# Attention steps regrouped over four PSUM banks, with a shorter magnitude guard and Newton step

**Profile.** The page is one execution under the profiler, slowest core; times in us unless marked ns, Lnnn a source line. Parts: engine busy times, 40 slices in busy tenths (PEclk is TensorE's granted clock), DMA queues, the critical chain, the costliest instruction groups (busy, mean ns, idle before and its releaser), DMA issues.

```text
span 2346.5 us, 38102 instructions
## 1 busy us (share of the span) xinstructions
PE 2239.0 (95%) x13723; PEld 2083.5 (89%) x13723; DVE 1763.4 (75%) x3093; ACT 994.9 (42%) x1677; POOL 505.1 (22%) x331
## 2 busy tenths in 40 slices
PE   3799999999999989999999999999999999999999
PEld 2799999999999879999998899899898899999998
DVE  7898888888873777777677777676777777776775
ACT  3455555555554433334433334333343333343332
POOL 0000000000000323233222233232332233332232
PEclk9799999999999999999999999999999999999999
DMA  4211111111112131111111121111011211111111
GB/s 128 71 34 51 50 49 49 49 49 49 49 38 96 41 108 55 46 36 54 54 54 54 62 100 55 54 54 54 27 54 55 81 54 34 48 54 54 54 54 28
DMA packets 70736, 131.42 MB, mean 56 GB/s; under 512 B 5512, under 2 KB 36488, under 8 KB 70536
## 3 DMA queue, kind: packets, MB, share of 16 engines
q1 hardware_dynamic: 70536, 129.14, 17.1%
HBM read 114.96 MB, written 14.16 MB: 55 GB/s over the span
## 4 chain that ended last, share of the span: by engine, by line
PE 63%; DVE 15%; issue 12%; ACT 6%; POOL 3%; DMA 0%; DVEq 0%; SPq 0%; POOLq 0%; ACTq 0%
PE bank L1473 10%; PE bank L1474 10%; PE bank L1475 10%; PE bank L1618 8%; PE bank L1620 8%; PE bank L1619 8%; PE bank L1459 2%; POOL h_l L581 2%; PE bank L1460 2%; PE bank L1464 1%; DVE tmp L897 1%; POOL w_l L567 1%; ACT ubuf L668 1%; ACT ubuf L670 1%; PE bank L1454 1%
## 5 line engine op out<-in xcount | busy, mean ns | idle before, releaser
L1618 PE MATMUL bank<-w_h,h_h 128*128 128x384 f32 x1536 | 516.4, 336 | 12.0 <-DVE acc L1290 6.8
L1620 PE MATMUL bank<-w_h,h_l 128*128 128x384 f32 x1536 | 514.1, 335 | 0.0
L1619 PE MATMUL bank<-w_l,h_h 128*128 128x384 f32 x1536 | 514.1, 335 | 0.0
L581 POOL TENSOR_TENSOR h_l<-u_s,h_h 128x512 fp32r<-128x512 f32 x192 | 245.0, 1297 | 977.9 <-ACT h_h L801 977.9
L1473 PE MATMUL bank<-x_h,w_h 128*128 128x512 f32 x1056 | 414.9, 393 | 2.9 <-DVE u_s L1264 2.9
L1474 PE MATMUL bank<-x_l,w_h 128*128 128x512 f32 x1056 | 414.4, 392 | 0.0
L1475 PE MATMUL bank<-x_h,w_l 128*128 128x512 f32 x1056 | 413.5, 392 | 0.0
L1290 DVE SCALAR_TENSOR_TENSOR acc<-bank,prob,acc 128x384 f32<-128x384 f32 x352 | 214.3, 612 | 172.5 <-PE bank L1620 170.1
L1618 PEld LDWEIGHTS bank<-w_h,h_h 128*128 128x128 f32 x1536 | 288.8, 188 | 18.9 <-DVE acc L1290 9.7
L1619 PEld LDWEIGHTS bank<-w_l,h_h 128*128 128x128 f32 x1536 | 289.0, 188 | 2.0
L1620 PEld LDWEIGHTS bank<-w_h,h_l 128*128 128x128 f32 x1536 | 288.8, 188 | 0.0
(11 more groups left out here) (174 smaller groups left out, 4167.7 us busy)
## 6 DMA issues: line engine op xcount, KB each, us to landing
stage<-w_ SPq DMA_DIRECT2D x48, 768.0 KB, 6.6
w_raw<-w_ SPq DMA_DIRECT2D x96, 384.0 KB, 3.7
qb<-q_in_ SPq DMA_DIRECT2D x24, 192.0 KB
kb<-k_in_ SPq DMA_DIRECT2D x24, 192.0 KB
vb<-v_in_ SPq DMA_DIRECT2D x24, 192.0 KB
x_hi<-x2h_s SPq DMA_DIRECT2D x36, 128.0 KB, 1.8
x_lo<-x2l_s SPq DMA_DIRECT2D x36, 128.0 KB, 1.8
x_h<-x_hi SPq DMA_DIRECT2D x3, 1536.0 KB, 11.2
```

The costliest lines, as they stand in the source:

```text
L581: pool.tensor_tensor(tiles_of(h_l, name), group_sum(name), tiles_of(h_h, name).bitcast(F32), ALU.subtract).then_inc(hl_done, 1)
L1618: pe.matmul(dst, h_h[:, f, t_], w2h[:, fw], start=n == 0, stop=False)
L1619: pe.matmul(dst, h_h[:, f, t_], w2l[:, fw], start=False, stop=False)
L1620: mm = pe.matmul(dst, h_l[:, f, t_], w2h[:, fw], start=False, stop=n == 3)
```

**Starting point.**

| what | before |
|---|---|
| time, median of 3 (lowest to highest) | 2348.39 us (2347.06 to 2349.95) |
| the profiled execution: its own time, its span | 2348.33 us, 2346.5 us |
| busy over the span: TensorE, VectorE, ScalarE, GpSimd | 2239.0, 1763.4, 994.9, 505.1 us |
| 0 to 50 us: TensorE busy, VectorE busy | 14.16, 38.91 us |
| 50 to 223.4 us: TensorE busy, VectorE busy, granted clock | 148.30, 149.39 us, 0.88 |
| 632.4 to 745 us: TensorE busy, VectorE busy | 110.28, 70.02 us |
| 745 to 800 us: TensorE busy, VectorE busy | 48.38, 32.89 us |
| q's product on VectorE in one pair of units and in the next, on the chain that ended last | at 474.51 and 532.94 us |
| `scale`'s reduction (L881), mean | 544 ns |
| `p_inv`'s middle operation (L979), mean | 360 ns |
| TensorE's wait for `x2l_s` on VectorE, after 745 us | 4.2 us, once |

**Computes.**

```python
mag = np.sqrt(a_re * a_re + a_im * a_im)
scale = np.minimum(mag, 0.999) / (mag + 1e-06)
a_re_n, a_im_n = (a_re * scale, a_im * scale)
...
for t in range(S):
    ar, ai = (a_re_n[:, :, t, :, None], a_im_n[:, :, t, :, None])
    new_re = ar * S_re - ai * S_im
    new_im = ar * S_im + ai * S_re
    kv = np.einsum('bhd,bhe->bhde', k[:, :, t], v[:, :, t])
    S_re, S_im = (new_re + kv, new_im)
    y[:, :, t] = np.einsum('bhd,bhde->bhe', q[:, :, t], S_re)
```

```python
g = np.where(pos, h, np.where(neg, 0.0, (h + beta) ** 2 / (4.0 * beta)))
...
for e in range(E):
    h = np.maximum(x @ w1[e], 0.0)
    ye = h @ w2[e]
    out += P[:, e:e + 1] * ye
```

**Change tried.** The thirteen steps of a unit are now five bunches and the transposes of y, in four banks: p in banks 0 and 1, the inverses in 2 and 3, q and k in all four, the scores in 0 and 1, y in 2, the state in 3. Between the bunches stand products of the tiles. Each bank's free state is waited for by a semaphore of its own kind, where one counter served all. To free a bank, the three accumulators of the dense pair share two banks; a matmul with one row of zeros clears the shared one in each group. The order of VectorE and ScalarE follows the new order of the bunches. The smallest magnitude that guards the inverses came from a reduction of its own; now ScalarE's squaring pass hands out their sum over the row. The Newton step of 1/|p|^2 takes two VectorE operations for three, with its sign and factor moved into k's product. The split of the dense pair's output takes two operations a group for three. Ten pieces of the weights' low parts are spread over units 2 to 4 where they stood in units 2 and 3. The last gate stands one product later in the first experts' block.

```diff
-        att, hb, accb = bank[0:3], bank[3:5], bank[5:8]
+        att, hb = bank[0:4], bank[4:6]
+
+        acc1 = bank[6:8]
+        accb = [acc1[n // 2][:, n % 2 * GW:(n % 2 + 1) * GW] for n in range(KT)]
...
-                act.activation(sq[:, 1], yr_u[:], ACT.Square, scale=2.0 ** -22).then_inc(ysq_done, 1)
+
+                if u:
+                    act.wait_ge(floor_done, u)
+                act.activation(sq[:, 1], yr_u[:], ACT.Square, scale=2.0 ** -22, accum_out=ysum[:]).then_inc(ysq_done, 1)
...
                 dve.wait_ge(scaling, n + 2)
                 dve.tensor_scalar(sq[:, 0], yr_u[:], -MAX_MAG * EPS_Y * 2.0 ** -23, EPS_Y, ALU.mult, ALU.min)\
                    .then_inc(scaling, 1)
-                dve.tensor_reduce(ymin[:], yr_u[:].rearrange("p k t -> p (k t)"), AX.X, ALU.min).then_inc(scaling, 1)
+                dve.tensor_scalar(r_last[:, u % 4, KT:KT + 1], ysum[:], 2.0 ** 64, None, ALU.mult).then_inc(floor_done, 1)
                 dve.wait_ge(scaling, n + 3)
                 dve.scalar_tensor_tensor(sq[:, 1], yr_u[:], 1.0 / EPS_Y, sq[:, 0], ALU.add, ALU.mult)\
                    .then_inc(scaling, 1)
                 dve.wait_ge(scaling, n + 4)
-                dve.scalar_tensor_tensor(r_last[:, u % 4, KT:KT + 1], ymin[:], 2.0 ** 18, ymin[:], ALU.mult, ALU.mult)\
-                   .then_inc(floor_done, 1)
-                dve.wait_ge(scaling, n + 5)
...
                 dve.wait_ge(r0_done, u + 1)
                 dve.tensor_tensor(pm[:], pm[:], rr[:], ALU.mult).then_inc(r_step, 1)
-                dve.wait_ge(r_step, n + 1)
-                dve.tensor_scalar(pm[:], pm[:], -2.0 ** 60, 2.0 ** 31, ALU.mult, ALU.add).then_inc(r_step, 1)
-                dve.wait_ge(r_step, n + 2)
-                dve.tensor_tensor(rr[:], rr[:], pm[:], ALU.mult).then_inc(r_done, 1)
+                dve.wait_ge(r_step, u + 1)
+                dve.scalar_tensor_tensor(rr[:], pm[:], 2.0 ** -29, rr[:], ALU.subtract, ALU.mult).then_inc(r_done, 1)
                 dve.wait_ge(r_done, u + 1)
-                dve.tensor_scalar(r_last[:, u % 4, 0:KT], rr[:, :, 127], 2 * R_MAX, None, ALU.min)\
...
-                dve.wait_ge(act_ev, u * ACT_EV + 6)
...
+            FIRST_LO = {2: ((), (6, 7), (7, 8), (8, 10)), 3: ((10, 11), (11, 12), (12, 13), (13, 14)),
+                        4: ((14, 15), (15, 16), (), ())}
+
             def unit(u):
                 even = u % 2 == 0
-                moe = u >= 2
                 t = 4 * (u - 2) - 1
-                more = u + 1 < UNITS
+                more, scales = u + 1 < UNITS, u + 3 < UNITS
+                scans = not even and more
                 pair = u // 2 + 1
-                scans = not even and more
-                by_qk(u, 0)
-                if u > 2:
-                    g_lo(t - 1)
+
+                def low_parts(s):
+                    if u in FIRST_LO and FIRST_LO[u][s]:
+                        first_lo(*FIRST_LO[u][s])
+
+
+                by_q(u)
                 if not even and u >= 5:
                     gate_out(u // 2 - 2)
-                if u > 2:
-                    g_max(t)
+                tile_max(t - 1)
+                if scans:
+                    blocks(pair, BLOCKS_AHEAD, BLOCKS_AHEAD + 1)
+                by_k(u)
+                tile_lo(t - 1)
+                low_parts(0)
                 if even:
                     final(u + 1)
                 if scans:
-                    blocks(pair, 1, 5)
-                by_qk(u, 1)
-                if u > 2:
-                    g_lo(t)
-                if moe:
-                    g_max(t + 1)
+                    blocks(pair, BLOCKS_AHEAD + 1, 5)
+
+                tile_max(t)
                 if even:
                     p_sum(u + 1)
-                    if u + 2 < UNITS:
-                        scale(u + 2)
                 if scans:
                     blocks(pair, 5, NI)
+                tile_lo(t)
+                low_parts(1)
+                if even and u + 2 < UNITS:
+                    scale(u + 2)
+                if scans:
                     scan_init(pair)
-                    scan(pair, 0, 1)
+
                 masked(u)
-                if u < 4:
-                    first_lo(SPLIT_AT[2 * u], SPLIT_AT[2 * u + 1])
-                if moe:
-                    g_lo(t + 1)
-                    g_max(t + 2)
+                tile_max(t + 1)
                 if even:
                     p_inv(u + 1)
-                    if u + 3 < UNITS:
-                        scale_sum(u + 3)
                 if scans:
-                    scan(pair, 1, 4)
-                state_add(u)
+                    scan(pair, 0, 2)
+                tile_lo(t + 1)
+                low_parts(2)
+                if scans:
+                    scan(pair, 2, 3)
+                if even and scales:
+                    scale_sum(u + 3)
+
+                tile_max(t + 2)
                 if even and u >= 4:
                     x2_lo(u // 2 - 2)
-                if moe:
-                    g_lo(t + 2)
+                if scans:
+                    scan(pair, 3, 4)
+                tile_lo(t + 2)
+                low_parts(3)
                 if scans:
                     final(u + 1)
-                if moe:
-                    g_max(t + 3)
+                if even and scales:
+                    scale(u + 3)
+                state_add(u)
+                if even and scales:
+                    blocks(pair, 1, BLOCKS_AHEAD)
                 if scans:
                     p_sum(u + 1)
-                if u < 4:
-                    first_lo(SPLIT_AT[2 * u + 1], SPLIT_AT[2 * u + 2])
                 x_lo(u)
...
-                    pe.wait_ge(dve_ev, d + 2)
-                if i == 4:
-                    pe.wait_ge(pinv_done, u + 1)
-                    if u % 2 and u >= 5:
-                        pe.wait_ge(lg_done, u // 2 - 1)
-                if i == 5:
-                    pe.wait_ge(act_ev, a + 1)
-                if i == 6:
-                    pe.wait_ge(act_ev, a + 2)
-                    pe.wait_ge(dve_ev, d + 4)
-                if i == 8:
-                    pe.wait_ge(act_ev, a + 3)
-                    pe.wait_ge(bound_done, u + 1)
-                if i == 9:
-                    pe.wait_ge(act_ev, a + 4)
-                if i == 10:
-                    pe.wait_ge(dve_ev, d + 6)
...
-                    pe.wait_ge(last_done, u + 1)
-                    pe.wait_ge(floor_done, u + 1)
-                    pe.matmul(dst[:, DM:DM + KT + 1], ones[:], r_last[:, u % 4], start=True, stop=True)
-                if i in (0, 1, 4, 5):
-                    src = (p, pinv)[i // 4][:, i % 2]
+            def to_tokens(u, src, done, first_bank):
+
+                for n in range(2):
+                    if first_bank == 2 and n == 0:
+
+                        if u:
+                            pe.wait_ge(xl_done, u)
+                        pe.wait_ge(last_done, u + 1)
+                        pe.wait_ge(floor_done, u + 1)
+                        pe.matmul(att[2][:, DM:DM + KT + 1], ones[:], r_last[:, u % 4], start=True, stop=True)
+                    if first_bank == 2 and n == 1 and u:
+
+                        pe.wait_ge(state_done, u)
                     for kk in range(KT):
-                        mm = pe.transpose(dst[:, kk * 128:(kk + 1) * 128], src[:, kk], ident[:])
-                elif i < 8:
-                    src = (qt, kt)[i // 4]
+                        mm = pe.transpose(att[first_bank + n][:, kk * 128:(kk + 1) * 128], src[:, n, kk], ident[:])
+                    mm.then_inc(done, 1)
+
+            def p_by_tokens(u):
+                pe.wait_ge(p_done, u + 1)
...
+                    if m == 0 and n == 0:
+
+                        pe.matmul(acc1[0][:].rearrange("p (a t) -> p a t", t=128), nought[:],
+                                  nought[:].unsqueeze(1).to_broadcast([1, 4, 128]), start=True, stop=False)
                     c_ = slice(n * 128, (n + 1) * 128)
                     for a in range(2):
                         f = 2 * m + a
-                        mm = three(accb[n][:, 0:GW], (w_out_h[:, f, c_], w_out_l[:, f, c_]),
+                        mm = three(accb[n], (w_out_h[:, f, c_], w_out_l[:, f, c_]),
                                    (g_h[:, t % 2, a * GW:(a + 1) * GW], g_l[:, t % 2, a * GW:(a + 1) * GW]),
-                                   f == 0, f == NF1 - 1)
+                                   f == 0 and n == 2, f == NF1 - 1 and n > 0)
                 mm.then_inc(out1_done, 1)
...
+                tile_in(t)
+                inverse_by_tokens(u)
+                tile_out(t - LAG)
+                q_and_k(u)
+                tile_in(t + 1)
+                tile_out(t + 1 - LAG)
+                scores(u)
+                tile_in(t + 2)
+                tile_out(t + 2 - LAG)
+                if u < 2:
+                    state_sum(u)
+                    y_sum(u)
+                else:
+                    y_sum(u)
+                    state_sum(u)
```

(203 more changed lines are left out.)

128 lines of the change are left out of this document (60 added, 68 removed).

**Effect.** The edit saved 1.5% of the run time.

The changed kernel takes 2314.24 us (median of 4 runs, 2312.7 to 2314.57) against 2348.57 us before (4 runs, 2347.06 to 2349.95): a ratio of 0.9853, with a 95% interval from 0.9836 to 0.987.

A forecast was written before the change was run, and what follows sets the result against it. TensorE sets the steady pace, busy 394.7 of 409.0 us. Savings of 14 us in the pairs, 5 in the start and 2 at the end, less 1 for new waits, gave 2328 us, range 2317 to 2341.

The forecast's parts named there:

- the waits of a pair: Steady part: 1.6 of 2.0 us of TensorE waits a pair go; net 1.4 us a pair, 14 us over 10 pairs.
- the start: Before the steady part: earlier first p and mostly no wait for xl, partly given back as waits for VectorE; 5 us less.
- the end of the dense pair: Fewer operations in the split and the later gate take some 2 us off the 4.2 us wait.
- the experts: The part behind the change, up to about 750 us, stays as it is but for the place of one gate.
- The clearing matmul: Steady part: the matmul with zeros gives back about 0.2 us a pair, estimated from 0.28 us for half its columns.
- new waits: Small new waits, place not named, take 1 us off the 21 us gain.
- more products between the bunches: Steady part, TensorE: two products of tiles, or one with another bunch, stand between feeding VectorE and needing its answer, instead of one.
- less VectorE work: Steady part: a reduction of 544 ns and an operation of 360 ns go per unit, some 2 us of 50.5 a pair.
- The first p: Start: TensorE waits 30.8 us for it; two reductions less ahead of it save 1 us.
- The way to the slower side: In-order VectorE and ScalarE queues cost TensorE 2.5 us in each of 11 pairs, start gives nothing: 2361 us; slower chance 0.06.

**Why the prediction was too small.**

The forecast was 20 us less, and 34 were measured. The direction and the place of the larger part were right. What failed is the size of four terms of the sum: the waits of a pair (13 us for all pairs forecast, 19.5 measured), the start (5 and 10.1), the end of the dense pair (2 less and 1.2 more) and the experts, put at nothing (5.8 less). The main cause of the gain is the new order of the work on VectorE and TensorE, which brings 27.6 of the 34.3 us without the shorter VectorE work.

- **The waits of a pair (forecast 1.4 us a pair, measured 2.44).** The forecast took TensorE's idle time for its loss: 2.0 us a pair, of which 1.6 would go. But the end of a matmul is modelled, and idle time counts from there. In the timeline of the kernel before one wait looks so:

```profile
516.63 0.28 PE L1474 MATMUL bank<-g_l,w_out_h 128*128 128x256 f32 x1
516.75 0.28 PE L1475 MATMUL bank<-g_h,w_out_l 128*128 128x256 f32 x1
517.72 0.46 PE L1459 MATMUL bank<-vb,at 128*128 128x96 f32 x2 [0.69 <-DVE at L1014]
```

Matmuls of this size start every 0.12 us, though each lasts 0.28. Without a wait the next would start at 516.87; it starts at 517.72, so the loss is 0.85 us where 0.69 is shown. Counted from start to start the five waits of a pair (two for q, two for k, one for masked scores) cost 3.0 us. All of them went. The clearing matmul took 0.43 us from start to start, not 0.2, and y's transposes ahead of it 0.42 us where they take 0.25 without it, so clearing costs 0.6 us. The timeline of the kernel after has it:

```profile
556.63 0.49 PE L1531 MATMUL bank<-ident,qt 128*128 128x128 f32 x3
557.05 0.50 PE L1565 MATMUL bank<-nought 1*128 1x512 f32 x1
557.48 0.39 PE L1536 MATMUL bank<-g_h,w_out_h 128*128 128x256 f32 x1
```

So 2.4 us were to be had, and 2.44 were measured. Over the eight steady pairs that is 19.5 us, where the forecast had 14 for ten pairs and took off 1 for new waits. The Trainium skill, "Perfetto Trace Analysis", section "Summary: the profiler window per engine type", says that the end which the profiler gives for TensorE is an estimate. The trace agrees, by 0.28 against 0.12 us.

- **What removes them.** The forecast named two things, more products between the bunches and less VectorE work, and did not part them. The main cause is the order: with the old guard and Newton step and the new order alone, the pair took 56.36 us and the kernel 2321.15 us, 27.6 of the 34.3 us. With the shorter work alone the pair took 57.91 us and the kernel 2335.46 us, 13.3 us less; the two overlap. Within the order, the forecast's reason was the distance on TensorE. That step fails for q and k: put back to one product's distance they cost 0.02 us a pair, and the kernel took 2317.0 us. What counts is what VectorE does ahead of them: with the chain that forms p back ahead of k's product, the wait for k returned, 0.55 us a pair, and the kernel took 2321.39 us. How much of the 2.05 us a pair that the order alone brings belongs to q and to the masked scores was not measured.

- **The start (forecast 5 us, measured 10.1).** The forecast expected VectorE, 86% busy, to give most of it back. The first p, for which 1 us was counted, came at 30.67 us against 30.77 (in a second profile at 29.94): ScalarE's second squaring pass now waits 0.77 us for VectorE to have read the first sum, each sum is an instruction of 0.19 us that puts ScalarE's next one 0.09 us later, and the second input was there 0.46 us later. The gain came in units 1 to 3: it stood at 4.2, 6.1 and 9.0 us at their transposes of y (4.1, 3.8 and 6.9 in the second profiles of both kernels). Part of it is the clock. From 64 to 110 us, first before, then after (length, busy times, granted clock):

```profile
64.00:110.00 46.00, 33.41 (x209) 31.56 (x208) 38.73 (x83) 21.23 (x35) 3.61 (x2) 0.69 0.14 39
```
```profile
64.00:110.00 46.00, 31.73 (x244) 29.79 (x244) 40.13 (x85) 23.97 (x42) 3.63 (x2) 0.81 0.19 57
```

The mean granted clock is 0.81 for 0.69. The scores of unit 1 took 3.90 us from their start to the next step before, and 1.96 after (2.70 in its second profile); in the steady part, at full clock, they take 1.70. Before, the granted clock from 64 to 69 us is 0.50, the lower of the two levels, 1.2 GHz, behind a chain of waits. How much of the 10.1 us the clock is was not parted.

- **The end of the dense pair (forecast 2 us less, measured 1.2 more).** The wait for the split of the dense pair's output grew from 4.2 to 4.7 us, and the clearing matmul of the shared bank, which now has this wait, took 0.69 us there. A gain by the gate's later place is not shown: over the first experts, where it would lie, the two profiles of the kernel after differ by 0.7 us.

- **The experts (forecast nothing, measured 5.8 us less).** No computation differs there but for the place of the gate. In the kernel before, VectorE stood still for 7.76 and 6.08 us at two returns of the loop over the experts, and in a second profile for 7.92 and 7.71 us at the same two; after the change the same places show 2.8 and 3.1 us. It is a property of the program, not of the execution, and it went with either half of the change alone. The two iterations of the loop that begin there took 130.6 and 128.9 us, counted from start to start, and 126.9 us each after the change. These 5.8 us are the whole difference of the first profiles; in the second profile of before they took 130.8 and 130.6 us. With other VectorE orders the whole part took 1556.8 to 1560.4 us.

By the times, what VectorE waits for at these returns is a load of code. The transfers of instructions in the window of the 7.8 us gap (1505.7 to 1513.4 us), and in that of the 2.8 us gap after the change (1477 to 1480 us), queue, count, MB and share:

```profile
q14 instruction: 2, 0.02, 1.1%
```
```profile
q14 instruction: 1, 0.01, 2.1%
```

In the long gap the first transfer starts 1.0 us behind the loop's branch, at 1506.1 us, and the second at 1511.4 us, 2.0 us before VectorE goes on. Between them the queues carry the experts' weights. In the third pass of the changed kernel no instruction transfer stands at the return (1989.7 to 1991.2 us), and VectorE is idle for 0.97 us, which the view puts down to ScalarE:

```profile
1991.19 0.69 DVE L1319 TENSOR_TENSOR u_s<-bank,p_s 128x512 f32<-128x512 f32 x1 [0.97 <-ACT p_s L819]
```

So it is at all 48 returns in the eight profiles: none without a transfer is over 1.0 us (10 returns), those with one, or with two at the same time, take 2.6 to 3.3 us (34), and the four with one behind the other, all in the kernel before, 6.1 to 7.9 us. At the gaps of 3 us that follow a single load, in the second pass of the kernel after, TensorE is not idle at all, so that only the long ones cost time. The Trainium skill, "Runtime: NRT & Kernel Launch", section "Instruction fetch mechanics", says that a taken branch whose target is not in the two pages of code at hand forces a fetch before the engine can go on. The trace agrees, by these transfers. Both halves of the change alter the number of VectorE's instructions ahead of the loops (3093 records in the whole kernel before, 3033 after), and each pass has its own copy of the loop; that the place of the loop in the code decides which return loads is likely, but was not tested, nor why the second load of the long gaps came so late.

The way to the slower side, queues that fit the new bunches badly, did not occur: no wait stands in the steady part.

**What to carry to other kernels.**

Where a full TensorE waits for short answers of another engine, look first at what that engine has queued ahead of the answer, and move the long chain behind it; more distance on TensorE brought nothing here once the answer came at once. Count such waits from start to start, not by the idle time shown, which here was a third short. A shorter chain brings little while another wait stands behind it (here 0.5 us a pair): measure the order and the work apart, as their gains overlap.

**What the runs showed that was not expected.**

- A return of the loop over the experts cost VectorE 1.0 us of idle time where no code was loaded, 2.6 to 3.3 us where the loads ran at once, and 6.1 to 7.9 us at two returns of the kernel before, where one load followed the other. Changes far ahead of the loop altered which returns load code, and with it the kernel's time by 5.8 us.
- The sum that ScalarE hands out of its squaring pass is an instruction of its own, of 0.19 us, fourteen times in the steady stretch; for that VectorE lost a reduction of 0.54 us.
- A matmul of a single row by 512 columns, which adds nothing, took 0.43 us from start to start in each of the seven groups of the steady stretch (0.69 us once, behind a wait of 4.7 us), where a product's matmul of 256 columns takes 0.12 us.
